# The last stage takes its tokens in expert order, and its first group is made inside the expert slots

### What does this kernel compute?

```python
for t in range(S):                                   # B, H, S, D = 4, 8, 768, 48
    cur = einsum('bhd,bhe->bhde', u * k[t], v[t])
    y[t] = einsum('bhd,bhde->bhe', r[t], state + cur)
    state = w * state + einsum('bhd,bhe->bhde', k[t], v[t])
x = y as (3072 tokens, 384)
e_idx = argmax(x @ w_gate + modality_bias[modality_id])       # 8 experts
gate = softmax(the same)[e_idx]
x = gate * (relu(x @ w1[e_idx]) @ w2[e_idx])                  # 384 -> 1024 -> 384
h = maximum(maximum(x @ m1, x @ m2), x @ m3)                  # 384 -> 768
out = h @ w_out                                               # 768 -> 384
```

### What was edited?

The rows of y get a 385th column with the token's number, and y is scaled by the gate as it leaves PSUM; the gate is stored to DRAM and gathered for each slot by GpSimd. The last stage takes the rows in expert order, with the empty places skipped, and the output tiles are scattered to their tokens' rows by an indirect transfer of GpSimd in place of SyncE's plain store. Its first 6 tiles need only the first 14 slots: the first four are gathered, transposed and split inside slots 19 to 22, and the next two are gathered there. The last slot is taken out of the loop and makes no hidden product of a following slot. ScalarE splits w1 ahead of the relu instead of behind it. The fill of the unused y rows is issued behind the first expert's loads.

```diff
 STAGE = 3 * DM
 M_PIECES = 3 * KD
 START_AT = CB - 1
+YW = DM + 1
+EARLY = 2 * (M_PIECES)
...
-            n_slots = eng.value_load(tab[0:1, T_MISC, 0:1], min_val=1, max_val=MAXSLOT)
+            for j in range(2 * M_PIECES, NT - 1):
+                body(j, j % 2, j // 2, j // 2 - 1 if j // 2 <= M_PIECES else None)
+            n_last = eng.value_load(tab[0:1, T_MISC, 1:2], min_val=NT - 1, max_val=MAXSLOT - 1)
+            with eng.If(n_last > NT - 1):
+                body(NT - 1, (NT - 1) % 2, (NT - 1) // 2, None)
             with eng.Fori(NT // 2, NSLOT // 2) as jj:
                 for par in range(2):
                     j = jj * 2 + par
-                    with eng.If(j < n_slots):
+                    with eng.If(j < n_last):
                         body(j, par, jj, None)
+            return n_last
...
-            sp.wait_ge(pool_const, 1)
...
-            def store(g, q):
-                tile = g * GRP + q
-                sp.wait_ge(o_copied, tile + 1)
-                sp.dma_start(out[bass.ds(tile * P, P), :], o_sb[:, q % 2, :]).then_inc(o_stored[q % 2], 16)
-
-            with sp.Fori(0, NG) as g:
-                for q in range(GRP):
-                    store(g, q)
...
+            def y_tail(j, ring, buf):
+                pool.tensor_copy(idx_y[:, ring:ring + 1], idx_g[:, bass.ds(j, 1)]).then_inc(idy_set, 1)
+                pool.tensor_copy(buf[:, DM:DM + 1].bitcast(I32), idx_i[:, bass.ds(j, 1)]).then_inc(id_set, 1)
+                pool.wait_ge(idy_set, j + 1)
+                pool.nop(nofuse=True)
+                pool.indirect_dma_start(
+                    out=gate_s[:, ring:ring + 1], out_offset=None, in_=gate_dram,
+                    in_offset=bass.IndirectOffsetOnAxis(ap=idx_y[:, ring:ring + 1], axis=0)
+                ).then_inc(gate_in[ring], 16)
+
+            def keep_ids(t, c):
+                pool.tensor_copy(ids_all[:, bass.ds(t, 1)], yg[:, c, DM:DM + 1].bitcast(I32)).then_inc(ids_kept, 1)
+
+            def slots_before(t):
+                return t + 1 + E
+
+            def gather_y(t, c, rows=y_dram):
+                pool.tensor_copy(idx_now[:, 2 + c:3 + c], row_i[:, bass.ds(t, 1)]).then_inc(pos_set, 1)
+                pool.wait_ge(pos_set, t + 1)
+                if not isinstance(t, int):
+                    pool.nop(nofuse=True)
+                pool.indirect_dma_start(
+                    out=yg[:, c, :], out_offset=None, in_=rows,
+                    in_offset=bass.IndirectOffsetOnAxis(ap=idx_now[:, 2 + c:3 + c], axis=0)
+                ).then_inc(yg_in[c], 16)
+
+            def early_rows(t):
+                for c in range(2):
+                    pool.wait_ge(y_stored[c], (slots_before(t) + 1 - c) // 2 * 16)
+                gather_y(t, t % 2, y_dram[0:slots_before(t) * P, :])
+
+            def rows_free(t, c):
+                pool.wait_ge(ytr_done, t + 1)
+                if not isinstance(t, int):
+                    pool.nop(nofuse=True)
+                keep_ids(t, c)
+                pool.wait_ge(ids_kept, t + 1)
+
             def slot(j, par, jj, piece):
                 pool.wait_ge(xtr_done, j + 2)
                 pool.nop(nofuse=True)
                 gather(j + 3, (par + 1) % 2)
-
-            slots(pool, slot)
-
-
-            n_stored = [pool.value_load(tab[0:1, T_MISC, 2 + c:3 + c], min_val=NT // 2, max_val=NSLOT // 2)
+                if isinstance(j, int) and j == 0:
+                    pool.wait_ge(gate_stored, 16)
+                wait_from_first(pool, y_stored[par], jj * 16)
+                if not isinstance(j, int):
+                    pool.nop(nofuse=True)
+                y_tail(j, par, y_sb[:, par, :])
+                if isinstance(j, int) and j == EARLY:
+                    pool.wait_ge(rows_ready, 1)
+                    for t in range(2):
+                        early_rows(t)
+                if isinstance(j, int) and EARLY < j <= EARLY + GRP:
+                    rows_free(j - EARLY - 1, (j - EARLY - 1) % 2)
+                    early_rows(j - EARLY + 1)
+
+            n_last = slots(pool, slot)
+            pool.wait_ge(m_split, M_PIECES + 1)
+            y_tail(n_last, 2, y_last)
+
+            def store(g, q):
+                t = g * GRP + q
+                if not (isinstance(g, int) and g == 0):
+                    pool.wait_ge(o_stored[q % 2], g * 32 + q // 2 * 16 - 16)
+                    pool.nop(nofuse=True)
+                pool.tensor_copy(idx_out[:, q:q + 1], ids_all[:, bass.ds(t, 1)]).then_inc(out_idx_set, 1)
+                pool.wait_ge(out_idx_set, t + 1)
+                pool.nop(nofuse=True)
+                pool.wait_ge(o_copied, t + 1)
+                pool.nop(nofuse=True)
+                pool.indirect_dma_start(
+                    out=out, out_offset=bass.IndirectOffsetOnAxis(ap=idx_out[:, q:q + 1], axis=0),
+                    in_=o_sb[:, q % 2, :], in_offset=None
+                ).then_inc(o_stored[q % 2], 16)
+
+            n_stored = [pool.value_load(tab[0:1, T_MISC, 2 + c:3 + c], min_val=(NT - 1) // 2, max_val=NSLOT // 2)
                         for c in range(2)]
             for c in range(2):
                 pool.wait_ge(y_stored[c], n_stored[c] * 16)
                 pool.nop(nofuse=True)
-
-            def gather_y(g, q):
-                pool.tensor_copy(idx_now[:, 2 + q:3 + q], pos_i[:, bass.ds(g * GRP + q, 1)]).then_inc(pos_set, 1)
-                pool.wait_ge(pos_set, g * GRP + q + 1)
-                pool.nop(nofuse=True)
-                pool.indirect_dma_start(
-                    out=yg[:, q, :], out_offset=None, in_=y_dram,
-                    in_offset=bass.IndirectOffsetOnAxis(ap=idx_now[:, 2 + q:3 + q], axis=0)
-                ).then_inc(yg_in[q], 16)
-
-            for q in range(GRP):
-                gather_y(0, q)
-            for q in range(GRP):
-                pool.wait_ge(y_scaled, q + 1)
-                gather_y(1, q)
+            pool.wait_ge(y_last_stored, 16)
+            pool.wait_ge(y_filled, 16 * (NSLOT - NT))
...
                 for f in range(1, KF2):
                     low(g * KF2 + f, f)
                     if more and f <= GRP:
-                        pool.wait_ge(y_scaled, (g + 1) * GRP + f)
-                        gather_y(g + 2, f - 1)
+                        t = (g + 1) * GRP + f - 1
+                        rows_free(t, (f - 1) % 2)
+                        if not isinstance(t, int):
+                            pool.nop(nofuse=True)
+                        gather_y(t + 2, (f - 1) % 2)
+                for q in range(GRP):
+                    store(g, q)
...
+            act.wait_ge(gate_ready, 1)
+            act.dma_start(gate_dram.rearrange("(p t) o -> p (t o)", p=P), gate[:, :]).then_inc(gate_stored, 16)
...
+            def slot(j, par, jj, piece):
+                early = j - EARLY - 1 if isinstance(j, int) and EARLY < j <= EARLY + GRP else None
+                if isinstance(j, int) and j == EARLY + GRP:
+                    act.wait_ge(y_filled, 16 * (NSLOT - NT))
+                turned_hi(j)
                 act.wait_ge(h_done, j * 2 + 2)
                 x_hi(j + 2, par)
 
@@ -723,8 +818,10 @@
                     seg = act.value_load(tab[0:1, T_SEG, bass.ds(j, 1)], min_val=0, max_val=E - 1)
                     other = act.value_load(tab[0:1, T_OTHER, bass.ds(j, 1)], min_val=0, max_val=1)
                     split_hi(range(W1_PIECES, PIECES), seg + 1, bass.ds(other, 1))
+                split_w1(j + 1)
                 relu(j + 1)
-                split_w1(j + 1)
+                if early is not None:
+                    y_hi(0, early, 0)
...
+            n_last = slots(act, slot)
+            turned_hi(n_last)
+            act.wait_ge(ey_copied, n_last + 1)
+            act.wait_ge(id_set, n_last + 1)
+            act.nop(nofuse=True)
+            act.dma_start(y_dram[bass.ds(n_last * P, P), :], y_last).then_inc(y_last_stored, 16)
...
+            link(dve.scalar_tensor_tensor(out=idxf[:, 2, :], in0=idxf[:, 0, :], scalar=float(NT),
+                                          in1=ps[:, PA, NIDX:2 * NIDX], op0=ALU.mult, op1=ALU.add))
+            link(dve.tensor_scalar(idx_g[:, :], idxf[:, 2, :], 0.0, None, ALU.max))
...
+                if early is not None:
+                    if early == 0:
+                        dve.wait_ge(y_filled, 16 * (NSLOT - NT))
+                    y_lo(0, early, 0)
                 dve.wait_ge(ey_done, j + 1)
                 wait_from_first(dve, y_stored[par], jj * 16)
-                dve.tensor_copy(y_sb[:, par, :], ps[:, YB, 0:DM]).then_inc(ey_copied, 1)
-
-            slots(dve, slot)
-
-
-            def y_lo(g, q, par, bank=OB + 1):
-                dve.wait_ge(yhi, g * GRP + q + 1)
-                dve.tensor_tensor(yTl[:, par, :, q * P:(q + 1) * P],
-                                  ps[:, bank, 0:DM].rearrange("p (c t) -> p c t", c=KD),
-                                  yTh[:, par, :, q * P:(q + 1) * P].bitcast(F32), ALU.subtract).then_inc(ylo, 1)
```

(173 more changed lines are left out.)

50 lines of the change are left out of this document (33 added, 17 removed).

### What did one profiled run look like?

How to read it: one execution, slowest core, us unless ns; L and a number is a source line. 1 busy time by engine, 2 the same in 40 slices (tenths; PEclk the granted TensorE clock), 3 DMA queues, 4 the chain that set the end, 5 groups by cost and what they waited for, 6 DMA issues and landing times.

```text
span 749.4 us, 14947 instructions
## 1 busy us (share of the span) xinstructions
PE 672.5 (90%) x4653; PEld 586.4 (78%) x4654; DVE 291.1 (39%) x545; ACT 253.7 (34%) x552; POOL 226.2 (30%) x256
## 2 busy tenths in 40 slices
PE   1879997038999999899999769999999999999998
PEld 1768886027999999799999648898888988988987
DVE  7989996965222223522222112203212122032020
ACT  2756774224233334433322133213123132131211
POOL 8976781622111111111111063303113033032120
PEclk9989999559999999999999969999999999999999
DMA  7979993236122222622211030010001001100101
GB/s 187 286 227 266 285 314 139 84 106 211 33 63 63 63 63 63 210 63 63 64 43 42 22 84 22 22 43 24 29 34 32 31 31 31 42 21 21 43 0 43
DMA packets 32540, 65.89 MB, mean 88 GB/s; under 512 B 7616, under 2 KB 22080, under 8 KB 32496
## 3 DMA queue, kind: packets, MB, share of 16 engines
q1 hardware_dynamic: 20352, 40.75, 18.3%
q10 hardware_dynamic: 8496, 13.37, 5.6%
q0 software_dynamic: 3648, 11.21, 5.4%
HBM read 49.20 MB, written 16.12 MB: 87 GB/s over the span
## 4 chain that ended last, share of the span: by engine, by line
PE 82%; DVE 6%; issue 4%; POOL 3%; DMA 3%; ACT 1%; ACTq 0%; DVEq 0%; POOLq 0%
PE ps L1264 67%; PE ps L1150 3%; PE ps L1290 3%; PE ps L1180 3%; PE ps L1190 1%; PE ps L1175 1%; PE ps L1255 1%; DMA xg<-x_rows,idx_now 1%; DMA x_rows<-y_sb 1%; PE ps L1316 1%; DVE aT L854 1%; PE ps L1210 1%; PE ps L1197 1%; PE ps L1160 1%; DVE totp L960 1%
## 5 line engine op out<-in xcount | busy, mean ns | idle before, releaser
L1264 PE MATMUL ps<-yTh,minw_hi 128*128 128x512 f32 x324 | 128.8, 397 | 1.3 <-DVE yTl L1101 1.3
L1264 PE MATMUL ps<-yTh,minw_lo 128*128 128x512 f32 x324 | 127.0, 392 | 0.0
L1264 PE MATMUL ps<-yTl,minw_hi 128*128 128x512 f32 x324 | 126.9, 392 | 0.0
L597 POOL TENSOR_TENSOR h2l<-max,h2h 128x512 fp32r<-128x512 f32 x36 | 46.5, 1293 | 202.4 <-ACT h2h L765 202.4
L1108 DVE TENSOR_TENSOR max<-ps,max 128x512 f32<-128x512 f32 x36 | 24.9, 692 | 180.4 <-PE ps L1264 180.4
L1264 PEld LDWEIGHTS ps<-yTh,minw_hi 128*128 128x128 f32 x324 | 61.3, 189 | 13.7 <-issue 1.6
L1264 PEld LDWEIGHTS ps<-yTh,minw_lo 128*128 128x128 f32 x324 | 61.2, 189 | 13.0
L1264 PE MATMUL ps<-w2h,hTh 128*128 x208 | 69.8, 336 | 1.4 <-DVE hTl L1077 1.4
L1264 PEld LDWEIGHTS ps<-yTl,minw_hi 128*128 128x128 f32 x324 | 61.3, 189 | 12.1
L1264 PE MATMUL ps<-w1h,xTh 128*128 (+1 forms) x162 | 67.4, 416 | 3.0 <-ACT xTh L673 2.4
L1264 PE MATMUL ps<-w2h,hTl 128*128 x208 | 69.9, 336 | 0.0
(11 more groups left out here) (188 smaller groups left out, 1187.3 us busy)
## 6 DMA issues: line engine op xcount, KB each, us to landing
rkv_sb<-in_rkv SPq DMA_DIRECT2D x24, 576.0 KB, 6.8
rkT<-in_rk_turned SPq DMA_DIRECT2D x48, 192.0 KB, 4.4
y_rows<-y_sb ACTq DMA_DIRECT2D x26, 192.0 KB, 3.5
x_rows<-y_sb ACTq DMA_DIRECT2D x24, 192.0 KB, 5.6
stage<-in_w SPq DMA_DIRECT2D x9, 512.0 KB, 4.4
out<-o_sb SPq DMA_DIRECT2D x24, 192.0 KB, 1.9
stage<-in_w SPq DMA_DIRECT2D x6, 576.0 KB, 3.9
m_raw<-in_m_in ACTq DMA_DIRECT2D x9, 384.0 KB, 3.5
```

Of the source, the lines that this page charges most:

```text
L597: pool.tensor_tensor(h2l[:, f, :], max2[:, f % 2, :], h2h[:, f, :].bitcast(F32), ALU.subtract).then_inc(h2lo, 1)
L1264: last = pe.matmul(out_ap, a(k), b(k), start=(k == 0 and n == 0), stop=(k == chunks - 1 and n == 2))
```

### How long did it take before?

| what | value |
|---|---|
| median of 3 runs | 757.57 us (752.37 to 757.81) |
| profiled execution, its own time | 751.15 us |
| its span | 749.4 us |
| TensorE matmul busy | 672.5 us (90%) |
| VectorE, ScalarE, GpSimd busy | 291.1, 253.7, 226.2 us |
| TensorE in 180 to 300 us | 120.00 of 120.00 us, granted clock 1.00 |
| TensorE in 430 to 440 us | 3.60 of 10.00 us, granted clock 0.54 |
| TensorE in 450 to 749 us | 296.10 of 299.00 us, granted clock 1.00 |

### Did it help?

The kernel now needs 0.7% less time.

The changed kernel takes 751.06 us (median of 18 runs, 746.32 to 753.10) against 756.84 us for the kernel before (18 runs): ratio 0.993, 95% interval 0.9912 to 0.9947. It is faster by 5.8 us where 15 were forecast.

What follows compares the result with a forecast made beforehand. TensorE was taken to bound the kernel, with only the passage open. Savings of 15.5, 1.5 and 4.5 us, together 21.5, less costs of 6.6, gave a net 15 us: 742.5 us, range 736 to 750.

Steps and rivals of the forecast that it cites:

- The passage is 15.5 us idle, and goes.: Between the last expert product and the last stage's first product, TensorE idles 15.5 us; making tiles in slots 19-22 removes it.
- the hidden product for a slot that did not exist: In the slot after the last, dropping a hidden product computed for nothing, and its transposes, saves 4.5 us in all.
- In the last slot nothing covers the wait for the split hidden tile, 2.5 us.: In the last slot, the uncovered wait from the end of the transposes to the split hidden tile costs 2.5 us.
- A slow start of 1.5 us goes too.: After the gap, 54 products took 14.06 us against 12.5 at the slots' pace; the 1.5 us difference goes.
- The last tile leaves by an indirect transfer, some 2.3 us more.: At the end, GpSimd's indirect transfer, 0.73 and 3.03 us against 1.9 plain, costs some 2.3 us more with its issue.
- The last stage is otherwise as before.: In the last stage TensorE already runs without a gap; only the passage before it is open; no size given.
- The transposes moved into the slots cost 1.3, the small steps ahead of them 0.5, the gate's gather and the earlier split of w1 nothing.: Four y transposes in busy slots cost 1.3 us, VectorE steps before the first slot 0.5; gate gather and w1 split free.
- The way named for the other side: At the end and in output tiles, a scatter landing after say 10 us gives back the gain: about 765 us.

### Why was the prediction wrong?

The forecast was 742.5 us, a gain of 15; the gain was 5.8. The main cause of the small gain is that the new work of GpSimd at the very end drags its closing drain into the measured time: from TensorE's last product to the end the kernel took 11.05 us instead of 3.0, where the forecast allowed 2.3 more. With SyncE's plain stores put back and nothing else (the output's rows then stand in expert order) this was 3.0 us again, and the kernel took 744.9 us. The second cause stands at the passage from the slots to the last stage, where the engines walked through 7 empty slots: with the loop cut to the slots that exist, and the scatter kept, the kernel took 746.1 us. With both edits it took 737.1 us where the changed kernel on the same chip took 750.0.

Point by point, the times from the two traces:

- **"The passage is 15.5 us idle, and goes."** This held. The idle time in which the last y tile was stored, four tiles gathered and turned, is gone. So is the hidden product for a slot that did not exist, forecast at 4.5 us with its transposes. The whole passage, from the end of the 25th expert product to the first transposes for the second group, fell from 39.1 us (416.01 to 455.14) to 26.7 (418.49 to 445.18), 12.4 us.
- **"In the last slot nothing covers the wait for the split hidden tile, 2.5 us."** There is such a wait, but the forecast had only its last part: 6.1 us were lost. The forecast took the wait from a slot in the middle of the loop. But the last slot now stands behind the loop. TensorE came 2.49 us late to its transposes, and ScalarE had to store the slot before, walk 3.07 us through the empty slots and only then copy the hidden tile; ScalarE came last. With the walk cut short 3.2 us were left. The Trainium skill, on the page Advanced Engine Details and Errata, section "Control Flow Timing", gives about 108 ns for a compare-and-branch, by which seven would be an estimated 0.8 us; the trace shows 0.44 us for a whole empty slot, several instructions of 0.04 to 0.05 us each and the time between them.
- **"A slow start of 1.5 us goes too."** It did not go but grew. TensorE's 78 products behind the gap took 19.7 us where the pace of the slots gives 16.7 (4.2 for the 24 narrow and 12.5 for the 54 wide ones): 3.0 lost, at a granted clock of 0.50 in 424 to 430 us (some 0.2 of it at full clock too, by the slower pace told under the last stage). The new gap is shorter than the old one, and the clock still fell in it. With both edits, behind a gap of 4.1 us, it stayed at full speed and the products took 16.96; with the short loop alone, behind a gap as long, it fell and they took 18.53. The Trainium skill, on the page TensorE: Matmul & The Clock Gate, section "What's actually happening", has two levels of this clock, 1.2 and 2.4 GHz; the trace agrees, with expert products 0.32 us apart at 426 us and 0.17 at 417.
- **"The last tile leaves by an indirect transfer, some 2.3 us more."** This is the step that failed most. The forecast's own rows gave 1.9 us for it (0.73 and 3.03 less 1.9), and the scatter was cheaper still: 2.6 us to land, and SyncE, which waits for the last one, went on at 742.2 us, 4.0 behind TensorE's last product where before it was 2.6. But the kernel ended at 749.3, since GpSimd's closing drain of 9.55 us began only at 739.6. The forecast had the path to the end run from the output tile's landing alone and put GpSimd's drain at nothing; the term was 8.0 us, not 2.3. The drain was in the trace of before, 5.8 us long, hidden because it began at 735.1, 11 us ahead of TensorE's end. One idle copy of 0.19 us put at the end of GpSimd in the kernel before made the tail 2.8 us longer and the kernel 0.3% slower; one late gather made the tail 4.9 us longer and the kernel 0.6% slower.
- **"The last stage is otherwise as before."** It took 293.1 us from the second group's first transposes to TensorE's end, against 291.2. TensorE waits 0.2 us in it, no more. The 27 products of one step take 6.27 us in the first, third and fifth group and 6.16 in the second and fourth, and 6.16 in all before; the slower groups are those that read the y tiles from the two buffers that the change put at another place in on-chip memory (`y0h` and `y0l`). Of their 18 steps 16 lie in this stretch, and 0.11 each makes 1.8. The other two stand among the 78 products behind the gap. That the place is the reason was not tried.
- **"The transposes moved into the slots cost 1.3, the small steps ahead of them 0.5, the gate's gather and the earlier split of w1 nothing."** If anything less: the slots up to that product took 240.4 us against 240.9, and the stretch from the end of attention to the second hidden product 45.2 against 45.8. Nowhere in the slots does TensorE wait for the gate, the relu or w1. That the steps ahead of the slots were no dearer is told by two traces, whose granted clocks fell at different moments there.

The sizes that were wrong are 5.7 at the end, 3.6 and 3.0 at the passage and 1.9 in the last stage, 14.2 in all, against 2.9 that came cheaper. By the two traces this leaves a gain of 3.7 of the 15 from the end of attention on; 18 runs of each kernel say 5.8. The two traces of the changed kernel differ by 1.7 in that stretch, so the rest is within what one trace can tell.

The way named for the other side, a scatter that lands after 10 us, did not come about. Its 765 us had no sum behind it: two landings 7 us later than the gather's make 756.5. The end was late for another reason. That GpSimd closes with a drain of 5.8 us, which late work would expose, could have been read from the trace of before, in the last row of each engine's queue; that it would grow to 9.55 could not.

### What carries over to other kernels?

GpSimd should be done before the others are: in this kernel its closing drain took 5 to 10 us, more with every indirect transfer, and it is free only while another engine still has that much to do, so the last stores belong on an engine whose drain is short (SyncE 7 ns, ScalarE 0.5 us). When a piece of work is taken out of a loop to stand behind it, count what every engine's sequencer still has to walk through, since a wait read in mid-loop does not hold there. And judge a change from the end of the last stage that both kernels share: here the attention stage, which the change hardly touches, moved by 6.5 us between traces, more than the whole effect.

### What did the runs show of the hardware that was not expected?

- GpSimd's closing drain grows with the number of indirect transfers that the kernel has made. Its record begins while GpSimd's last operation still runs, so it has to be counted from that operation's end. From there it lasted 4.75 and 4.74 us with 57 transfers, 5.05 with 58, 6.63 in both kernels with 80 and 8.58 in all three with 104: 0.08 us each (1.88 over 23, 1.95 over 24). The records themselves read 5.77 and 4.93, 6.26, 7.74 and 9.55 us. The packets of these transfers do not fit as the measure (3,648 with 57, 4,288 with 80 and 5,824 with 104, so 640 more cost as much as 1,536), and neither do the instructions that GpSimd executed (256, 353 and 401). The one with 58 is 0.2 us above the line, and why was not tried, nor what the drain does.
- After the same gap of 4.1 us at the passage TensorE's clock fell in one run (0.68 in 425 to 430) and held in another (1.00): 1.6 us apart for the same 78 products (18.53 and 16.96).
